# Second product of the first layer: two output tiles at a time, six products of 512 columns, then six of 256

## The diff under test

A call of `second_wide` now does two output tiles: the three matmuls of 512 columns of the first, those of the second, then the three of 256 columns of each. The wait for `y_rest_ready` stands ahead of the first of 256 columns, and `second_done` and `acc_rest` are raised behind the last of them, as before. `step_of` calls it half as often, at the same places.

```diff
@@ -1355,31 +1355,33 @@
 
             def second_wide(k, u):
 
-                e, step, f, o = k // STEPS, k % STEPS, u // DT, u % DT
+                e, step, f, first_o = k // STEPS, k % STEPS, u // 2, u % 2 * 2
                 q = 2 * k + f
-                if o == 0:
+                if first_o == 0:
                     hidden_wait(k, f)
                 opens, closes = step == 0 and f == 0, step == STEPS - 1 and f == 1
-                cols = slice(o * P, (o + 1) * P)
                 w_h, w_l, h_h, h_l = w_out_hi[q % 3], w_out_lo[q % 3], hid_hi[:, q % 3], hid_lo[:, q % 3]
+                wide, left = slice(0, N), slice(N, S)
+                for o in (first_o, first_o + 1):
+                    cols = slice(o * P, (o + 1) * P)
+                    if opens and e:
+                        pe.wait_ge(y_wide_ready, DT * (e - 1) + o + 1)
+                    pe.matmul(acc[o], w_h[:, cols], h_h[:, wide], start=opens, stop=False, skip_group_check=True)
+                    pe.matmul(acc[o], w_h[:, cols], h_l[:, wide], start=False, stop=False, skip_group_check=True)
+                    last = pe.matmul(acc[o], w_l[:, cols], h_h[:, wide], start=False, stop=closes, skip_group_check=True)
+                    if closes:
+                        last.then_inc(acc_wide, 1)
                 if opens and e:
-                    pe.wait_ge(y_wide_ready, DT * (e - 1) + o + 1)
-                wide = slice(0, N)
-                pe.matmul(acc[o], w_h[:, cols], h_h[:, wide], start=opens, stop=False, skip_group_check=True)
-                pe.matmul(acc[o], w_h[:, cols], h_l[:, wide], start=False, stop=False, skip_group_check=True)
-                last = pe.matmul(acc[o], w_l[:, cols], h_h[:, wide], start=False, stop=closes, skip_group_check=True)
-                if closes:
-                    last.then_inc(acc_wide, 1)
-                if opens and e:
-                    pe.wait_ge(y_rest_ready, 2 * (e - 1) + o // 2 + 1)
-                left = slice(N, S)
-
-                pe.matmul(rest(o), w_h[:, cols], h_h[:, left], start=opens and o % 2 == 0, stop=False, skip_group_check=True)
-                pe.matmul(rest(o), w_h[:, cols], h_l[:, left], start=False, stop=False, skip_group_check=True)
-                last = pe.matmul(rest(o), w_l[:, cols], h_h[:, left], start=False, stop=closes, skip_group_check=True)
-                if o == DT - 1:
+                    pe.wait_ge(y_rest_ready, 2 * (e - 1) + first_o // 2 + 1)
+                for o in (first_o, first_o + 1):
+                    cols = slice(o * P, (o + 1) * P)
+
+                    pe.matmul(rest(o), w_h[:, cols], h_h[:, left], start=opens and o == first_o, stop=False, skip_group_check=True)
+                    pe.matmul(rest(o), w_h[:, cols], h_l[:, left], start=False, stop=False, skip_group_check=True)
+                    last = pe.matmul(rest(o), w_l[:, cols], h_h[:, left], start=False, stop=closes, skip_group_check=True)
+                if first_o:
                     last.then_inc(second_done, 1)
-                elif closes and o == 1:
+                elif closes:
                     last.then_inc(acc_rest, 1)
 
             def second_out(k, u):
@@ -1412,7 +1414,7 @@
                 for i in range(N_PRODUCTS):
                     product(k, i)
                     if k - 1 < 2 * STEPS:
-                        for _ in range((0, 2, 0, 2, 0, 2, 2)[i] if k > 1 else (0, 0, 0, 2, 2, 2, 2)[i]):
+                        for _ in range((0, 1, 0, 1, 0, 1, 1)[i] if k > 1 else (0, 0, 0, 1, 1, 1, 1)[i]):
                             second_wide(k - 1, u)
                             u += 1
                     else:
```

## What the kernel has to compute

```python
def _moe_ref(x, w_in, w_out):          # first layer
    h = x @ w_in                       # (1536, 512) @ (512, 2048)
    g = np.maximum(h, 0.0) + np.log1p(np.exp(-np.abs(h)))
    return (g @ w_out).astype(np.float32)

def _moe2_ref(x, w_in, w_out):         # second layer
    h = x @ w_in
    g = h * np.clip(h + 3.0, 0.0, 6.0) / 6.0
    return (g @ w_out).astype(np.float32)

x = _moe_ref(attn_out.transpose(0, 2, 1, 3).reshape(1536, 512), ...)
return _moe2_ref(x, ...)
```

## Where the time went without the edit

| what | value |
|---|---|
| time, median of 3 runs | 754.31 us |
| time of the profiled execution | 753.02 us |
| its span | 751.3 us |
| granted TensorE clock, mean | 0.998 |
| TensorE busy with matmuls | 741.7 us, 99% |
| GpSimd busy | 549.7 us, 73% |
| VectorE busy | 525.3 us, 70% |
| ScalarE busy | 520.8 us, 69% |
| share of TensorE in the chain that ended last | 97% |
| TensorE busy, 256 to 380 us | 124.00 of 124.00 us, 708 matmuls, clock 0.99 |
| TensorE busy, 395 to 505 us | 110.00 of 110.00 us, 633 matmuls, clock 1.00 |

### Its profile

One profiled execution on the slowest core, in us unless ns is written; L12 is line 12 of the kernel. 1 busy time (PEld: TensorE's weight loads), 2 busy tenths in 40 slices (PEclk: granted clock), 3 DMA queues, 4 the chain that ended last, 5 costly groups with the idle time before them and its releaser, 6 DMA issues.

```text
span 751.3 us, 13144 instructions
## 1 busy us (share of the span) xinstructions
PE 741.7 (99%) x4374; PEld 678.9 (90%) x4374; DVE 525.3 (70%) x762; ACT 520.8 (69%) x1061; POOL 549.7 (73%) x492
## 2 busy tenths in 40 slices
PE   8999999999999799999999999999999999999998
PEld 7899999999989799999999999999898988989887
DVE  6888888888887678685567867655777655555542
ACT  5888888888887777877797787764655546454443
POOL 6446659879849889797768989767997777765640
PEclk9999999999999999999999999999999999999999
DMA  7577677678660411222111312131121314112102
GB/s 207 125 182 185 167 171 193 162 175 200 165 173 23 130 57 57 77 80 69 59 57 57 99 57 70 57 100 57 56 70 57 98 58 151 60 57 83 44 29 85
DMA packets 43475, 76.19 MB, mean 101 GB/s; under 512 B 8560, under 2 KB 14928, under 8 KB 43408
## 3 DMA queue, kind: packets, MB, share of 16 engines
q1 hardware_dynamic: 43264, 75.05, 35.9%
q10 hardware_dynamic: 144, 0.30, 0.1%
HBM read 47.64 MB, written 4.67 MB: 70 GB/s over the span
## 4 chain that ended last, share of the span: by engine, by line
PE 97%; DVE 1%; ACT 1%; issue 0%; POOL 0%; DVEq 0%; ACTq 0%; POOLq 0%
PE s_ps L1346 10%; PE s_ps L1348 10%; PE s_ps L1347 10%; PE o_ps L1315 9%; PE pt_ps L1295 9%; PE s_ps L1281 5%; PE s_ps L1283 4%; PE pt_ps L1402 3%; PE pt_ps L1403 3%; PE pt_ps L1401 3%; PE s_ps L1238 2%; PE s_ps L1368 2%; PE s_ps L1403 2%; PE s_ps L1402 2%; PE s_ps L1369 2%; PE pt_ps L1368 2%
## 5 line engine op out<-in xcount | busy, mean ns | idle before, releaser
L646 POOL TENSOR_TENSOR a_lo<-w_in_raw,a_hi 128x512 fp32r<-128x512 f32 x96 | 124.0, 1304 | 67.7 <-ACT a_hi L909 67.2
L1346 PE MATMUL s_ps<-b_hi,a_hi 128*128 128x384 f32 x448 | 151.4, 338 | 4.2 <-ACT x L817 4.2
L1348 PE MATMUL s_ps<-b_hi,a_lo 128*128 128x384 f32 x448 | 151.2, 338 | 0.0
L1347 PE MATMUL s_ps<-b_lo,a_hi 128*128 128x384 f32 x448 | 150.8, 337 | 0.0
L652 POOL TENSOR_TENSOR w_out_lo<-w_out_raw,w_out_hi 128x512 fp32r<-128x512 f32 x64 | 91.4, 1428 | 38.8 <-ACT w_out_hi L918 38.7
L1158 DVE TENSOR_TENSOR hid_lo<-hid,hid_hi 128x384 fp32r<-128x384 f32 x128 | 118.0, 941 | 1.7 <-ACT hid_hi L895 1.1
L1062 DVE TENSOR_TENSOR p_lo<-pt_ps,p_hi 128x512 fp32r<-128x512 f32 x144 | 99.2, 689 | 25.8 <-ACT p_hi L800 22.4
L800 ACT ACTIVATE p_hi<-pt_ps 128x512 fp32r<-128x512 f32 x144 | 85.9, 597 | 29.8 <-PE pt_ps L1295 29.8
L1056 DVE TENSOR_REDUCE neg_max<-s_ps 128x1 f32<-128x768 f32 x96 | 91.2, 950 | 2.2 <-PE s_ps L1283 0.8
L1346 PEld LDWEIGHTS s_ps<-b_hi,a_hi 128*128 128x128 f32 x448 | 84.7, 189 | 7.2 <-issue 4.5
L791 ACT ACTIVATE probs<-s_ps,neg_max 128x768 f32<-128x768 f32 x96 | 86.2, 898 | 2.5 <-DVE neg_max L1056 0.9
(11 more groups left out here) (191 smaller groups left out, 1842.8 us busy)
## 6 DMA issues: line engine op xcount, KB each, us to landing
w_in_raw<-in_w_in SPq DMA_DIRECT2D x64, 256.0 KB, 3.2
w_out_raw<-in_w_out SPq DMA_DIRECT2D x64, 256.0 KB, 2.6
qk_raw<-in_qk SPq DMA_DIRECT2D x16, 384.0 KB, 3.5
v_raw<-in_v SPq DMA_DIRECT2D x16, 192.0 KB, 3.5
kb<-qk_lo SPq DMA_DIRECT2D x16, 192.0 KB, 2.9
inv_all<-inv_dram SPq DMA_DIRECT2D x16, 192.0 KB, 3.3
o_low<-o_sb SPq DMA_DIRECT2D x16, 192.0 KB, 3.1
out_y<-y_out SPq DMA_DIRECT2D x12, 256.0 KB, 2.7
```

The source lines that it names most:

```text
L646: pool.tensor_tensor(lo[:, 2 * part:2 * part + 2], raw[:, part % 2], hi[:, 2 * part:2 * part + 2].bitcast(f32), ALU.subtract).then_inc(a_r ...
L1346: pe.matmul(dst, a_h[:, a, d], b_h[:, b, d], start=opens and d == 0, stop=False, skip_group_check=True)
L1347: pe.matmul(dst, a_h[:, a, d], b_l[:, b, d], start=False, stop=False, skip_group_check=True)
L1348: last = pe.matmul(dst, a_l[:, a, d], b_h[:, b, d], start=False, stop=d == 1, skip_group_check=True)
```

## A guess before measuring

The prediction took TensorE's stream to set the first layer's pace and width switches to cost nothing, with 64 pairs moving 0.6 us at most. It therefore forecast no change, 754.2 us, with a range of 753.0 to 755.4.

## Measured

New time over old: 1.0018, so close to no change.

The kernel takes 755.08 us after the change (median of 22 runs, 754.10 to 756.12) against 753.70 us before on the same chips (22 runs, 752.77 to 754.87): a ratio of 1.0018, with a 95% interval of 1.0012 to 1.0024. It is slower by 0.18%, some 1.4 us.

What follows compares the result with a forecast made beforehand.

Steps and rivals of the forecast that it cites:

- TensorE's stream: First layer, 250 to 505 us: TensorE sets the pace, its only idle time one 4.2 us wait for x tiles.
- the turn between token blocks: First layer: one bank needed 0.35 us earlier, another 0.7 us later; both copied well before, so no wait.
- their 0.116 us: First layer's second products: six narrow matmuls in a row keep taking 0.116 us each, as loads start one product ahead.
- The way to a much slower end: Narrow runs of six: the last three go at the load record's 0.19 us, adding 14 us, to 768 us.
- its likeliest case: Whole kernel: time stays within 0.2% of before, chance 0.85.
- the price of the order: Inside each first-layer pair: switching widths shows no cost that fewer switches could save; 64 pairs move 0.6 us at most.
- One rate of 0.4535 ns a column: First layer: rate from twelve 384-column products taking 2.09 us; by it a pair's 4,608 columns also take 2.09 us.

## Looking back

### Why the prediction was wrong

In what follows a pair is the twelve matmuls of second product for two output tiles, six wide ones of 512 columns and six narrow ones of 256. Behind each of the 64 pairs stand matmuls of 384 columns of the first product, twelve in 46 places and six in 18. A distance is the time from one matmul's start to the next one's.

**Where it was right.** It took TensorE's stream as the only thing that sets the pace in the first layer, and expected no new wait there, at the turn between token blocks or elsewhere. The only long wait is the one of before, 4.2 us. It expected six narrow matmuls in a row to keep their 0.116 us: six take 0.704 us, 0.117 each. The way to a much slower end that it named, weight loads falling behind in the longer narrow run at 14 us (its product, 3 x 0.07 x 64, is 13.4), did not come about. Its time of 754.2 us in a range of 753.0 to 755.4 holds the measured 755.08 us, and so does its likeliest case, a change of less than 0.2% either way. But that range is 2.4 us wide and the effect 1.4 us, and the three runs that it started from had a median of 754.31 us where 22 runs have 753.70. What it said is that nothing would change, and the kernel became slower by 0.18% (0.12 to 0.24%).

**The step that failed** is the price of the order, which it put at nothing. It had read that the pair and the twelve matmuls behind it take 2.09 us each, at one rate for each column, took this for proof that switching widths costs nothing, and set 0.6 us as the most that 64 reordered pairs could move. It had the pace of one order and took it for the pace of all. The main cause of the measured outcome is that the order of widths in the matmul stream changes how fast the same matmuls stream, the first products behind the pair included. With the wide ones first and then the narrow ones, pair and following twelve matmuls take 4.200 us where they took 4.174 us. The pair's own 6 ns, 0.4 us over 64 pairs, would have kept to the 0.6 us; the other 20 ns come behind the pair, where the prediction had no term. There the five first matmuls of the first product go from 178, 174, 175, 173 and 173 ns to 174, 177, 185, 176 and 182. Over 64 places this is 1.21 us of the 1.24 us by which the first layer's stretch grew. Ordering the same matmuls narrow, wide, wide, narrow in 56 of 64 pairs takes the delay away (4.160 us, 753.18 us against 753.27 before). Keeping the change's widths but sending the narrow ones to two banks (4.200 us, ratio 1.0019), or exchanging the two tiles' narrow groups (4.200 us, ratio 1.0009 with an interval of 1.0000 to 1.0019), keeps it. So it is the sequence of widths, and neither the bank nor the order of tiles.

**Why the argument looked sound.** One rate of 0.4535 ns a column fitted 256, 384 and 512 columns to the 0.01 us of the rows. But it was the mean of a pair and of a first product that were both disturbed, and by the same 7 ns: 2.087 us each, with 4,608 columns and twelve matmuls in each. That two disturbed stretches are equal does not show that either is free. The measure was in the first product's later matmuls, which keep 173.3 ns. The steady distance of 384 columns is 173.3 ns and that of 512 columns 226.7 ns, five times in a row in the order narrow, wide, wide, narrow; at the granted clock of 1.00 (the 2.4 GHz level) the columns alone are 160 and 213.3 ns, so both are 13.3 ns over. For 256 columns no steady distance is seen (112 to 124 ns); by the same sum it would be 120 ns, an estimate from those two. By these the pair is 2.080 us and the twelve matmuls 2.080 us, 4.160 in all, which is what the order narrow, wide, wide, narrow took. Before lay 14 ns over that, and its wide matmuls 27 (229, 233, 236 and 235, 227, 227), of which the narrow ones, under 120 ns each, gave back a part; the change lies 40 ns over it. "TensorE: Matmul & The Clock Gate" in the Trainium skill, section "Wait — 56ns, not 53.3ns?", has the same form for the distance between starts, N columns at 2.4 GHz and a constant, with about 2.5 ns as the constant. This trace agrees with the form for 384 and 512 columns; its constant for these fp32r products, each with its own weight load, is 13.3 ns, and the measurement decides.

**A row of before warned of it.** In the second layer nine wide products stand ahead of each first product, and its first six matmuls take 171, 175, 178, 185, 176 and 182 ns there. The same instructions take 178, 174, 175, 173, 173 and 173 in the first layer. What stands ahead of a product mattered already. The prediction looked only at the stretch that was changed and at matmuls inside the pair, and it summed up to the pair's end, while the bill came behind it.

**What stays open** is the mechanism inside TensorE. Some things are ruled out. Other engines are, since 59 of the 64 places take the same time to 1 ns (2.086 or 2.087 us for the pair before, 2.092 or 2.093 after), whatever runs beside them. So are the waits for semaphores, since places where two matmuls of the pair and the six behind it wait and places where six or seven do show the same times. The bank, the tile order, a narrow run of six (wide, narrow, narrow, wide: 4.181 us) and a wide run of six (narrow, wide, wide, narrow: 4.160 us) are ruled out by runs. A run of six of one width directly ahead of the first product goes with the slow product nearly everywhere in the traces, but breaking it with one wide matmul only moved the delay into the pair (4.194 us).

The places where a pair's first wide matmul was held up do not keep to the rule. In the changed kernel there are five, with 250 to 414 ns to the next start in place of 229, and behind all five the product was quick: 2.087 to 2.089 us where twelve matmuls follow, in place of 2.107. One of them:

```profile
286.87 0.42 PE L1369 MATMUL s_ps<-hid_hi,w_out_hi 128*128 128x512 f32 x1
287.13 0.39 PE L1370 MATMUL s_ps<-hid_lo,w_out_hi 128*128 128x512 f32 x1
...
289.00 0.34 PE L1346 MATMUL s_ps<-b_hi,a_hi 128*128 128x384 f32 x1
...
291.09 0.39 PE L1369 MATMUL pt_ps<-hid_hi,w_out_hi 128*128 128x512 f32 x1
```

In the kernel before there are five too, and behind one of them, after 320 ns, the product was slow in the unchanged order, 2.114 us in place of 2.087 (the next pair's start less the product's, 416.62 - 414.51):

```profile
412.31 0.48 PE L1368 MATMUL s_ps<-hid_hi,w_out_hi 128*128 128x512 f32 x1
412.63 0.40 PE L1369 MATMUL s_ps<-hid_lo,w_out_hi 128*128 128x512 f32 x1
...
414.51 0.34 PE L1346 MATMUL s_ps<-b_hi,a_hi 128*128 128x384 f32 x1
...
416.62 0.39 PE L1368 MATMUL pt_ps<-hid_hi,w_out_hi 128*128 128x512 f32 x1
```

With the narrow ones in two banks, three of four places held up in the middle of the stretch were quick (2.087 to 2.090 us) and one was not (2.108 us).

So the delay hangs on the timing of the stream and not on the list of instructions alone, though in the 59 undisturbed places the order of widths decides it. What in TensorE the timing has to meet, no run here shows.

### What to carry to other kernels

In a stream of matmuls with no gap, the order of widths is worth up to 1% of the stretch (4.160 to 4.200 us here), and its cost can show behind the reordered part: sum to the point where the distances are steady again. Compare a block with the steady distance of its matmuls (173.3 ns for 384 columns here), and not with another block's mean, before calling an order free. A short and direct test is the same products in another order, read from starts in the trace: 26 ns for each of 64 places was plain there, while the time moved by 0.18%. The quickest order, narrow, wide, wide, narrow, is 14 ns a place under before in the trace; in time it is at the edge of what the runs can tell (ratios 0.9995 and 0.9988, the second with an interval of 0.9978 to 0.9999).

### What the runs showed of the hardware

- fp32r matmuls, each with its own load of 128 columns, at granted clock 1.00: steady starts are 173.3 and 226.7 ns apart for 384 and 512 columns, 13.3 ns over the column time in both. Matmuls of 256 columns are 112 to 124 ns apart, 117 in the mean of six in a row.
- The same matmul takes 173 to 185 ns from start to start by what went before it, with nothing waiting. The fifth of a first product takes 182 ns behind wide, wide, narrow, narrow and 173 behind narrow, wide, wide, narrow, and these two orders differ only from the eighth matmul ahead of it on.
- The pattern repeats to 1 or 2 ns, except where a matmul ahead of it was held up: then the same order can give the other pattern (after 320 ns in place of 229 in the kernel before: 2.114 us for the twelve in place of 2.087).
- In the second layer, where nine matmuls of 512 columns alternate with twelve of 384, the nine take 2.081 us against 2.040 at the steady distances and the twelve 2.106 against 2.080: 67 ns over in each such pair of blocks.
